# Expert loop of an attention and mixture-of-experts kernel: x and h transposed next to each other, the last tile written out behind the loop

**Trace summary.** One profiled execution on the slowest core, in us unless ns is written; L12 is line 12 of the kernel. 1 busy time (PEld: TensorE's weight loads), 2 busy tenths in 40 slices (PEclk: granted clock), 3 DMA queues, 4 the chain that ended last, 5 costly groups with the idle time before them and its releaser, 6 DMA issues. The chain is left out here.

```text
span 863.3 us, 14404 instructions
## 1 busy us (share of the span) xinstructions
PE 835.5 (97%) x5390; PEld 535.7 (62%) x5391; DVE 468.2 (54%) x668; ACT 398.2 (46%) x570; POOL 336.1 (39%) x326
## 2 busy tenths in 40 slices
PE   5899999999999999999999998999999999999995
PEld 4687787887887878878788774543333333333331
DVE  4577577675676766867867554632232332422322
ACT  1566565665655655655656551233223223232230
POOL 6663573473374365366357401021122122221211
PEclk7899999999999999999999998999999999999999
DMA  9623524534433467344762105667615374001100
GB/s 216 169 62 98 145 62 104 139 72 115 118 104 97 108 70 153 97 104 103 195 160 97 36 9 185 243 223 247 232 40 171 111 264 164 24 32 31 36 24 18
DMA packets 55368, 100.93 MB, mean 117 GB/s; under 512 B 28629, under 2 KB 28629, under 8 KB 55320
## 3 DMA queue, kind: packets, MB, share of 16 engines
q1 hardware_dynamic: 51752, 90.03, 38.7%
q0 software_dynamic: 3568, 10.23, 3.7%
HBM read 90.78 MB, written 9.99 MB: 117 GB/s over the span
## 5 line engine op out<-in xcount | busy, mean ns | idle before, releaser
L840 DVE TENSOR_REDUCE negmax<-psum 128x1 f32<-128x1152 f32 x144 | 195.4, 1358 | 100.6 <-PE psum L518 79.1
L658 ACT ACTIVATE probs<-psum,negmax 128x1152 f32<-128x1152 f32 x128 | 156.7, 1224 | 71.8 <-DVE negmax L840 67.6
L518 PE MATMUL psum<-kstack,qstack 128*128 128x384 f32 x768 | 171.0, 359 | 9.2 <-DVE kstack L407 5.7
L543 PE MATMUL psum<-ident,probs 128*128 128x128 f32 x1152 | 160.2, 275 | 3.2 <-ACT probs L658 2.8
L543 PEld LDWEIGHTS psum<-ident,probs 128*128 128x128 f32 x1152 | 134.0, 142 | 15.6 <-issue 6.2
L518 PEld LDWEIGHTS psum<-kstack,qstack 128*128 128x128 f32 x768 | 132.2, 194 | 16.8 <-ACT probs L658 10.9
L1316 PE MATMUL psum<-wbuf,shared 128*64 x288 | 129.0, 601 | 3.8 <-DVE second L1508 3.8
L1318 PE MATMUL psum<-second,shared 128*64 128x512 f32 x288 | 129.0, 601 | 0.0
L1297 PE MATMUL psum<-wbuf,xgT 128*64 x288 | 127.4, 595 | 0.3 <-issue 0.3
L1299 PE MATMUL psum<-second,xgT 128*64 128x512 f32 x288 | 127.4, 595 | 0.0
L653 ACT ACTIVATE pT<-psum 128x512 f32<-128x512 f32 x160 | 95.3, 595 | 68.5 <-PE psum L543 66.8
(11 more groups left out here) (239 smaller groups left out, 980.3 us busy)
## 6 DMA issues: line engine op xcount, KB each, us to landing
wbuf<-in_w SPq DMA_DIRECT2D x64, 512.0 KB, 4.6
qraw<-in_q_t SPq DMA_DIRECT2D x64, 288.0 KB, 5.0
kraw<-in_k_t SPq DMA_DIRECT2D x64, 288.0 KB, 6.0
vraw<-in_v_t SPq DMA_DIRECT2D x16, 576.0 KB, 5.6
x_rows<-x_out SPq DMA_DIRECT2D x32, 128.0 KB
second<-in_w SPq DMA_DIRECT2D x8, 512.0 KB, 7.9
x_rows<-x_out SPq DMA_DIRECT2D x32, 16.0 KB
e_rows<-early_rows SPq DMA_DIRECT2D x4, 72.0 KB, 5.6
```

What stands on the lines that cost most here:

```text
L518: last = nc.tensor.matmul(dst[:, third, 0:THIRD], qstack[p % 2][:, part, tile_cols(side, i)], kstack[p % 2][:, side, third * THIRD:(third ...
L543: last = nc.tensor.transpose(dst[:, i * P:(i + 1) * P], probs[side][:, i, c * P:(c + 1) * P], ident[:])
L658: nc.scalar.activation(probs[side][:, i, :].rearrange("p (a b) -> p a b", a=3), slot(f, i)[:, :, 0:THIRD], ACT.Exp, bias=negmax[:, p % 2, ...
L840: nc.vector.tensor_reduce(negmax[:, p % 2, col:col + 1], slot(f, i)[:, :, 0:THIRD], AX.XY, ALU.max, negate=True).then_inc(max_ready, 1)
```

**Old kernel.**

| | us |
|---|---|
| median of 3 runs | 866.05 (865.8 to 866.7) |
| the profiled execution | 865.11 |
| its span, first to last instruction | 863.3 |
| TensorE busy in the span | 835.5 |
| DVE, ACT, POOL busy | 468.2, 398.2, 336.1 |

**Reference program.**

```python
D, E, F = 512, 8, 1024            # 4 batches, 576 tokens each
logits = einsum('bsd,de->bse', x, w_gate)
local_gate = sigmoid(x @ w_local)
for each batch, for each token s:
    e = argmax(logits[b, s]) if s == 0 or local_gate < 0.5 else prev_e
    prev_e = e
    p = softmax(logits[b, s])
    h = maximum(x[b, s] @ w1[e], 0)          # layer 1, 512 -> 1024
    out[b, s] = p[e] * (h @ w2[e])           # layer 2, 1024 -> 512
```

**Change tried.** Five things are changed.

- TensorE's pass becomes layer 1 of t, layer 2 of t - 1, the x transposes of t + 1, the h transposes of t.
- The four transposes of x go to two PSUM banks, two to each (the second is bank 7), and x is saved by halves of 256 columns, one by ACT and one by DVE, each with a semaphore of its own. Layer 1 waits for both.
- The first half of the h transposes is signalled by itself, and layer 2 waits for the second half only ahead of its second half. DVE saves hT ahead of y.
- The loops end one tile earlier. The last tile stands behind them: a quarter of its layer 1, layer 2 of the tile ahead, the rest of its layer 1, its h transposes, its layer 2. No x is transposed behind the last one, and POOL waits for the gather that is left over at its end.
- The first x transpose waits for the saving of the first early y, since bank 7 held it.

```diff
@@ -1005,7 +1005,7 @@
     row_tails = [rest_ps[:, 0:TAIL], psum[:, 6, 0:TAIL]]
     small_ps, start_ps, tok_ps = rest_ps[:, TAIL:TAIL + 2], rest_ps[:, TAIL + 2:TAIL + 3], rest_ps[:, P:2 * P]
     head_ps, table_ps = psum[:, 0, :], psum[:, 1, :]
-    h_ps, hT_ps, xT_ps, y_ps = psum[:, 0:2, :], psum[:, 2:4, :], psum[:, 4, :], psum[:, 5, :]
+    h_ps, hT_ps, xT_ps, y_ps = psum[:, 0:2, :], psum[:, 2:4, :], [psum[:, 4, :], psum[:, 7, :]], psum[:, 5, :]
     early_h_ps = [psum[:, 3:5, :], psum[:, 5:7, :]]
     early_hT_ps = [psum[:, 3:5, :], psum[:, 5:7, :]]
     early_xT_ps, early_y_ps = [psum[:, 7, :], psum[:, 5, :]], [psum[:, 7, :], psum[:, 6, :]]
...
@@ -1135,6 +1135,7 @@
         scatter(tile_count(pool, less=2))
         scatter(tile_count(pool, less=1))
         pool.wait_ge(scattered, 16 * count)
+        pool.wait_ge(gathered, 16 * count + 16)
         pool.wait_ge(early_out, 16 * EARLY)
 
 
@@ -1172,8 +1173,12 @@
             act.wait_ge(h_full, 2 * t + 1)
             nc.scalar.activation(h[:, 0:HALF], h_ps[:, 0, :], ACT.Relu).then_inc(h_saved_a, 1)
 
+        def save_x(t):
+            act.wait_ge(xT_full, t + 1)
+            nc.scalar.activation(xgT[:, 0:DC // 2, :].rearrange("p c d -> p (c d)"), xT_ps[0][:, 0:2 * P], ACT.Copy).then_inc(xT_saved_a, 1)
+
         def save_hT(t):
-            act.wait_ge(hT_full, t + 1)
+            act.wait_ge(hT_full, 2 * t + 1)
             nc.scalar.activation(hT[:, 0:4, :].rearrange("p c d -> p (c d)"), hT_ps[:, 0, :], ACT.Copy).then_inc(hT_saved_a, 1)
 
         def copy_second1(t, first=False):
@@ -1189,13 +1194,21 @@
             last.then_inc(second1_ready, 1)
 
         act.wait_ge(plan_ready, 1)
-        count = tile_count(act)
+        last = tile_count(act, less=1)
         copy_second1(0, first=True)
-        with act.Fori(0, SLOTS) as t:
-            with act.If(t < count):
+        save_x(0)
+        save_h(0)
+        copy_second1(1)
+        save_x(1)
+        save_hT(0)
+        with act.Fori(1, SLOTS) as t:
+            with act.If(t < last):
                 save_h(t)
                 copy_second1(t + 1)
+                save_x(t + 1)
                 save_hT(t)
+        save_h(last)
+        save_hT(last)
 
 
     @block.tensor
@@ -1284,21 +1297,24 @@
         def transpose_x(t):
             pe.wait_ge(gathered, 16 * (t + 1))
             for c in range(DC):
-                last = nc.tensor.transpose(xT_ps[:, c * P:(c + 1) * P], xg[:, c * P:(c + 1) * P], ident[:])
+                last = nc.tensor.transpose(xT_ps[c // 2][:, c % 2 * P:(c % 2 + 1) * P], xg[:, c * P:(c + 1) * P], ident[:])
             last.then_inc(xT_full, 1)
 
-        def layer1(t, expert):
-            pe.wait_ge(xT_saved, t + 1)
-            pe.wait_ge(w_ready, expert + 1)
-            pe.wait_ge(second1_ready, t + 1)
-            for half in range(2):
-                for c in range(DC):
-                    at = c * FF + half * HALF
-                    nc.tensor.matmul(h_ps[0:ROWS, half, :], xgT[:, c, 0:ROWS], wbuf[:, bass.ds(weights_at(expert) + at, HALF)],
-                                     start=(c == 0), stop=(c == DC - 1))
-                    last = nc.tensor.matmul(h_ps[ROWS:P, half, :], xgT[:, c, ROWS:P], second1[:, at:at + HALF],
-                                            start=(c == 0), stop=(c == DC - 1))
-                last.then_inc(h_full, 1)
+        def layer1(t, expert, first=0, end=2 * DC):
+            if first == 0:
+                pe.wait_ge(w_ready, expert + 1)
+                pe.wait_ge(second1_ready, t + 1)
+                pe.wait_ge(xT_saved_a, t + 1)
+                pe.wait_ge(xT_saved_b, t + 1)
+            for n in range(first, end):
+                half, c = n // DC, n % DC
+                at = c * FF + half * HALF
+                nc.tensor.matmul(h_ps[0:ROWS, half, :], xgT[:, c, 0:ROWS], wbuf[:, bass.ds(weights_at(expert) + at, HALF)],
+                                 start=(c == 0), stop=(c == DC - 1))
+                done = nc.tensor.matmul(h_ps[ROWS:P, half, :], xgT[:, c, ROWS:P], second1[:, at:at + HALF],
+                                        start=(c == 0), stop=(c == DC - 1))
+                if c == DC - 1:
+                    done.then_inc(h_full, 1)
 
         def transpose_h(t):
             pe.wait_ge(h_saved_a, t + 1)
@@ -1306,13 +1322,15 @@
                 if c == FC // 2:
                     pe.wait_ge(h_saved_b, t + 1)
                 last = nc.tensor.transpose(hT_ps[:, c // 4, (c % 4) * P:(c % 4 + 1) * P], h[:, c * P:(c + 1) * P], ident[:])
-            last.then_inc(hT_full, 1)
+                if c % 4 == 3:
+                    last.then_inc(hT_full, 1)
 
         def layer2(t, expert):
+            pe.wait_ge(second2_ready, t + 1)
             pe.wait_ge(hT_saved_a, t + 1)
-            pe.wait_ge(hT_saved_b, t + 1)
-            pe.wait_ge(second2_ready, t + 1)
             for c in range(FC):
+                if c == FC // 2:
+                    pe.wait_ge(hT_saved_b, t + 1)
                 nc.tensor.matmul(y_ps[0:ROWS, :], hT[:, c, 0:ROWS], wbuf[:, bass.ds(weights_at(expert) + W1COLS + c * D, D)],
                                  start=(c == 0), stop=(c == FC - 1))
                 last = nc.tensor.matmul(y_ps[ROWS:P, :], hT[:, c, ROWS:P], second2[:, c * D:(c + 1) * D],
@@ -1345,8 +1363,9 @@
         early_layer2(0, 5, 8)
         early_layer2(1, 0, 2)
         pe.wait_ge(plan_ready, 1)
-        count = tile_count(pe)
+        last = tile_count(pe, less=1)
         now, _ = experts_of(0)
+        pe.wait_ge(early_y_saved, 1)
         transpose_x(0)
         early_layer2(1, 2, 4)
         layer1(0, now)
@@ -1354,14 +1373,18 @@
         transpose_x(1)
         transpose_h(0)
         with pe.Fori(1, SLOTS) as t:
-            with pe.If(t < count):
+            with pe.If(t < last):
                 now, before = experts_of(t)
                 layer1(t, now)
+                layer2(t - 1, before)
                 transpose_x(t + 1)
-                layer2(t - 1, before)
                 transpose_h(t)
-        _, before = experts_of(count)
-        layer2(tile_count(pe, less=1), before)
+        now, before = experts_of(last)
+        layer1(last, now, 0, 2)
+        layer2(tile_count(pe, less=2), before)
+        layer1(last, now, 2, 2 * DC)
+        transpose_h(last)
+        layer2(last, now)
 
 
     @block.vector
@@ -1480,14 +1503,14 @@
 
         def save_x(t):
             dve.wait_ge(xT_full, t + 1)
-            nc.vector.tensor_copy(xgT[:].rearrange("p c d -> p (c d)"), xT_ps[:, :]).then_inc(xT_saved, 1)
+            nc.vector.tensor_copy(xgT[:, DC // 2:DC, :].rearrange("p c d -> p (c d)"), xT_ps[1][:, 0:2 * P]).then_inc(xT_saved_b, 1)
 
         def save_h(t):
             dve.wait_ge(h_full, 2 * t + 2)
             nc.vector.tensor_single_scalar(h[:, HALF:FF], h_ps[:, 1, :], 0.0, ALU.max).then_inc(h_saved_b, 1)
 
         def save_hT(t):
-            dve.wait_ge(hT_full, t + 1)
+            dve.wait_ge(hT_full, 2 * t + 2)
             nc.vector.tensor_copy(hT[:, 4:8, :].rearrange("p c d -> p (c d)"), hT_ps[:, 1, :]).then_inc(hT_saved_b, 1)
 
         def save_y(t, first=False):
@@ -1524,15 +1547,19 @@
         save_y(0, first=True)
         save_hT(1)
         copy_second2(1)
-        count = tile_count(dve)
+        last = tile_count(dve, less=1)
         with dve.Fori(2, SLOTS) as t:
-            with dve.If(t < count):
+            with dve.If(t < last):
                 save_h(t)
                 save_x(t + 1)
+                save_hT(t)
                 save_y(t - 1)
-                save_hT(t)
                 copy_second2(t)
-        save_y(tile_count(dve, less=1))
+        save_y(tile_count(dve, less=2))
+        copy_second2(last)
+        save_h(last)
+        save_hT(last)
+        save_y(last)
 
 
 def build(nc, ctx, q_t, k_t, v_t, gates, w1, w2, out):
```

4 lines of the change are left out of this document (2 added, 2 removed).

**Forecast.** TensorE alone was taken to bound the expert loop. Gains of 4.8 us (joined transposes) and 3.2 (end), less 0.3 (x save), gave 7.7 us, so 866.05 became 858.4 us; range 857.0 to 861.5.

**Outcome.** Faster: a run takes 0.89% less time than it did.

| | before | after |
|---|---|---|
| median, timed side by side | 866.38 (4 runs, 865.8 to 867.8) | 858.89 (4 runs, 857.3 to 860.1) |
| ratio, 95% interval | | 0.9911 (0.9895 to 0.9927) |
| profiled execution, its span | 865.11, 863.3 | 860.07, 858.3 |
| last matmul of the attention part starts | 526.50 | 530.97 |
| from there to layer 1 of tile 1 | 52.75 | 51.37 |

The lower rows are starts, and differences between starts, in the two traces. They show that two things happened in the profiled execution. The expert loop with its end, which the change touches, is 8.24 us shorter. The attention part, which it does not touch, is 4.5 us longer. With the two small rows (1.4 us shorter, 0.1 longer) that gives the 5.0 us between the two profiled executions; the medians differ by 7.5.

A forecast was written before the change was run, and what follows sets the result against it.

The forecast's parts named there:

- The joined transposes: Expert loop: one group of transposes in place of two saves 0.30 us a pass, 4.8 us over 16 passes.
- The save of x: Ahead of layer 1 in each pass: x copies ready after 0.85 us against 0.81, charged 0.02 a pass, 0.3 in all.
- The bound of 0.26 a pass for a whole copy: Upper bound on waiting for x before layer 1, as if the half copy took 0.68 us; 4.2 us in all.
- The end: Last tile: last matmul pair moves from N + 27.61 to N + 24.44, a gain of 3.2 us.
- N: Moment at which layer 1 of the last tile would start without a wait; 829.60 in the trace before.
- the four pairs: Layer 1 matmul pairs of the last tile put ahead of the previous tile's layer 2; 1.72 us, ending at N + 3.5.
- The added wait for the early y: Before the loop: wait expected to lie behind the gather, not priced, bound 0 to 0.7 us.
- The clock falling in the new stall: Last tile: TensorE's idling lowers its clock, costing 1.6 us, time 860.0 (to 861.6); chance 22%.
- The late save: Ahead of layer 1 in the loop: x save arrives late, 0.15 us a pass, 2.4 in all, time 860.8; chance 8%.
- the joining without effect: Expert loop: joining the transposes saves nothing and only the end gains, time 862.9; chance 3%.
- The fall of the clock inside the loop: Joined block of 12 transposes lowers the clock, up to 1.64 us a pass, 885 if in all passes; chance 4%.

The follow-up runs named there:

- last tile alone: Changed kernel with the x transposes put back between the layers in the loop, last tile still written out; 861.05 us, ratio 0.9934 to before.
- the change, third trace: The changed kernel repeated without edit, beside the two versions with other ends; 858.09 us, ratio 0.9906 to before.
- x saved whole: Changed kernel with x transposed into one bank and saved by DVE alone, ACT no longer copying x; 860.67 us, ratio 0.9935 to before.
- eight pairs: Changed kernel with loops ending at the last tile and eight pairs of its layer 1, not four, ahead of the previous tile's layer 2; 856.15 us.
- the change, second trace: The changed kernel repeated without edit for a second profile; 856.68 us, ratio 0.9885 to before.
- ten pairs, ACT saves h: Changed kernel, loops ending at the last tile, ten pairs of layer 1 in front, ACT saving the second half of the last h; 854.59 us.
- one tile, joined: Changed kernel with each pair of 64-column matmuls made one matmul over all 128 rows, second expert left out of the result; 854.62 us, one run.
- one tile, before: Kernel before with each pair of 64-column matmuls made one 128-column matmul over all rows, second expert left out; 858.38 us, one run.
- joined alone: Changed kernel with the last tile kept in the loops as before, so only the joined transposes remain; 860.26 us, ratio 0.9926 to before.
- more transposes: Changed kernel with each x transpose in the loop done four times, 24 transposes in the joined block instead of 12; 883.86 us, one run.
- loops that end at the last tile: Changed kernel whose loops on TensorE, ACT and DVE end at the last tile instead of running empty passes; 862.9 us, one run.
- layer 1 whole: Changed kernel with the last tile's layer 1 whole ahead of layer 2 of the tile before it; 867.3 us, one run.

**Why the prediction was right, point by point.**

**The joined transposes.** Predicted 0.30 us a pass and 4.8 in all; measured 0.302, which is 4.8 over 16 passes, and 4.96 for this part by itself, end included. The working measured the 0.30 as the cost of a group beyond its transposes and read it as the change of tile. The runs with equal tiles bear that reading out: with the change of tile gone, nothing of the 0.30 is left.

**The save of x.** Predicted a tie, charged 0.02 us a pass. Measured: no charge, 0.055 us to spare. The copies took 0.42 and 0.38 us as estimated; the way from the copy to layer 1 was 0.29, where 0.36 had been read from a wait of another layer. The bound of 0.26 a pass for a whole copy was measured as 0.215.

**The end.** Predicted start of the last layer 1 at N + 1.7, of layer 2 at N + 4.2, of the last layer 2 at N + 17.95 and the last pair at N + 24.44. Measured N + 1.95, 4.02, 17.73 and 24.22. When the four pairs ran did not matter to the sum, as was said, and the loops without empty passes showed why. One figure of the working is slightly off: it took the slow clock's price as 8.07 - 6.43 = 1.64 us, but a layer 2 at full clock has 6.49 us from its first to its last pair (845.58 to 852.07), so the price was 1.58.

**Other places.** Layer 2 straight behind layer 1 had its w2 in time, and nothing waited for POOL. The added wait for the early y did not cost its 0 to 0.7 us; from layer 1 of tile 0 to that of tile 1 it was even 11.96 us instead of 12.32. Before, TensorE had idled 0.29 us on entering the loop, which it did not after. The cause was not tested, and these 0.36 us stand nowhere in the prediction.

**The sum.** Predicted a gain of 7.7 us; the traces have 8.24 + 0.36 = 8.6, and three comparisons of medians 7.5, 10.0 and 8.8. The 0.9 too little is 0.3 for x, 0.2 for the end, 0.36 at the entry, and a few hundredths for the passes. That the first median (858.89) fell 0.5 us from the predicted 858.4 is in part luck: the attention part moves the whole by more than that, and the two repetitions had 856.68 and 858.09.

**The rivals.** The clock falling in the new stall had 22% and 1.6 us. It is real: of the three traces of the change one shows it, at 1.38 us. The late save and the joining without effect did not come. The fall of the clock inside the loop did not come even with blocks of 24 transposes.

**What the prediction did not see.** It ended by saying that it would be wrong if the attention part moved, and that part moved, by 4.5 us in the profiled execution. Where the attention ended, and how long TensorE had waited for ACT's line 653 ahead of that:

| trace | TensorE waited for ACT | attention ended |
|---|---|---|
| before | 0 | 526.50 |
| last tile alone | 0 | 526.24 |
| the change, third trace | 0 | 526.68 |
| x saved whole | 0.2 | 527.01 |
| eight pairs | 1.1 | 527.58 |
| the change, second trace | 1.2 | 527.28 |
| the change, first trace | 1.7 | 530.97 |
| ten pairs, ACT saves h | 1.2 | 528.62 |
| one tile, joined | 2.2 | 528.68 |
| one tile, before | 0 | 530.12 |
| joined alone | 2.6 | 531.77 |
| more transposes | 3.3 | 532.46 |
| loops that end at the last tile | 2.0 | 532.54 |
| layer 1 whole | 3.8 | 533.50 |

The same kernel stands in three rows with 526.7, 527.3 and 531.0, so executions of one kernel differ by as much as the change's first trace did from before. Of before there is one trace only, but its 11 runs in the last group spread from 863.0 to 871.3 us. The standstill is not the only cause: the row without it at 530.12 was already 2.7 us behind before in the first 60 us, with a mean granted clock of 0.66 from 5 to 35 us (0.77 before). What ACT stands still for is not settled. The first trace has one packet of an instruction queue in these microseconds, which could mean a late fetch of instructions; but the kernel before has such a packet at the same place (at 330 us), and so has the third trace of the change (at 332 us), and neither stands still. That the change adds nothing here on average is likely from the medians, which lie below before by more than loop and end explain, and is not shown.

**What to carry to other kernels.**

When small tiles of TensorE alternate with full ones, count the changes of tile and not the instructions: here each pair of changes cost 0.30 us, and putting two groups next to each other saved one pair. Behind such a move the copy that used to have a layer's time to hide in becomes the tie that decides, so split it before it does. At the end of a pipeline, ask of each engine's written order what the last tile waits behind; filling a stall with work pays only up to the moment that another engine's copy sets. With the empty passes gone, eight pairs in front instead of four shortened the end by 1.7 us; ten pairs, with the save that stood behind that copy moved to an idle engine, by 0.6 more.

**What the runs showed of the hardware.**

- TensorE's clock after an idle stretch is not a matter of its length alone. After 1.88, 1.92 and 1.91 us in the same program it stayed at 2.4 GHz twice and fell to 1.2 GHz once (1.87, 1.91 and 2.08 us in three other versions kept it); after 3.13, 3.76, 3.82 and 3.93 us it fell in every trace. A fall cost 1.3 to 1.7 us. What decides at 1.9 us is open.
- Across a change of tile the weights were not loaded ahead: the first load of a layer in 128*64 tiles behind transposes starts with its matmul (696.39 and 696.39 before, 705.09 and 705.10 after the change). With the tiles alike and the operand ready it starts 0.11 us earlier, and transposes between layers cost nothing beyond their 0.11 each.
- Empty passes of a loop are not free even for an engine whose sequencer runs ahead: five of them took 3.7 us of TensorE's sequencer, which was 3.25 us ahead of the array, and 2.05 when 24 transposes in place of 12 stood at the end of the pass.
